# The last expert tile's rows added to the first group of the last stage in PSUM, and the first attention chunks in another order

### Which function is being tuned?

```python
# attention, for each step t
cur = np.einsum('bhd,bhe->bhde', u[None] * kt, vt)
y[:, :, t] = np.einsum('bhd,bhde->bhe', rt, state + cur)
state = wt[:, :, :, None] * state + np.einsum('bhd,bhe->bhde', kt, vt)
...
# experts, x is (3072, 384)
do_compute = x @ w_skip > 0
xc = x[do_compute]
e_idx = np.argmax(xc @ w_gate, axis=1)
...
h = np.maximum(xc[mask] @ w1[e], 0.0)
y[mask] = gate_w[mask, None] * (h @ w2[e])
...
out[do_compute] = xc + y
...
# last layer, x is the 3072 rows of out
h = x @ w_in
relu6 = np.clip(h + 3.0, 0.0, 6.0)
g = h * relu6 / 6.0
return g @ w_out
```

### What does the change do?

The product rows of the last tile no longer go through DRAM to reach the first group. The first group's rows are loaded once all tiles but the last have been scattered, and TensorE transposes them into PSUM without closing the sum. VectorE leaves gate times product in `delta`; ScalarE and VectorE split it into a high and a low part; and TensorE multiplies both by `in_group`, a 0/1 matrix that has a one where a row's place is a token of the first group, on top of the transposed rows. The sum with the kept rows moves from VectorE to GpSimd for all tiles, and its scatter of the last tile follows the first group's load. `in_group` is made in every tile by two comparisons of 128 x 512. Four more blocks of weights (3 to 6) may be loaded before the scatter has landed, the split of the first weight block stays ahead of the group's split and that of the second goes behind it, and each group's first product waits for one third of the split rows instead of for all.

At the start VectorE no longer fills the identity columns of `ew` (ScalarE does), waits for four constants only, takes the scans first, and copies `u` as soon as `u`'s own transfer is in; the gate's weights come in one transfer. GpSimd's zero rows are written after the first four chunks' products. The host pads `u_in` and `wg_in` to 128 rows. TensorE gets some more filling products in the beginning and in routing.

```diff
-            eng.wait_ge(plan, 1)
-            return eng.value_load(ntiles[0:1, 0:1], min_val=1, max_val=TILES)
+            eng.wait_ge(plan, 3)
+            return eng.value_load(ntiles[0:1, 0:1], min_val=2, max_val=TILES)
+
+        def ahead_of_last(eng):
+
+            eng.wait_ge(plan, 3)
+            return eng.value_load(ntiles[0:1, 1:2], min_val=1, max_val=TILES - 1)
...
@@ -397,30 +415,33 @@
                 load_w1(t + 1, expert(t + 1))
 
 
+            def load_group(g):
+                free(sp, tp_done, g * KD + (KD - 1), KD)
+                sp.dma_start(x_in[:], xb[bass.ds(g * GT, GT), :].rearrange("(a p) n -> p a n", p=P)).then_inc(xin_s, 16)
+
+            def store_group(g):
+                ready(sp, oa_done, g)
+                ready(sp, ov_done, g)
+                sp.dma_start(out[:, bass.ds(g * GT, GT)].rearrange("(a p) n -> p a n", p=P), o_sb).then_inc(o_out, 16)
+
+            sp.wait_ge(sc_out, ahead_of_last(sp) * (16 * SB) + 16)
+            sp.sem_inc(sp_turns, 1)
+            load_group(0)
             ready(sp, w1l_done, tiles * KD + (KD - 1))
             sp.wait_ge(gate_out, 16)
             sp.sem_inc(sp_turns, 1)
             for f in range(RAW):
                 load_block(f)
+            for i in range(SB):
+                sp.wait_ge(xg_in[i], tiles * 16 + 16)
+                sp.sem_inc(sp_turns, 1)
+            sp.wait_ge(gate_in, tiles * (16 * SB) + 16 * SB)
+            sp.sem_inc(sp_turns, 1)
+            for f in range(RAW, CLEAR):
+                load_block(f)
             sp.wait_ge(sc_out, tiles * (16 * SB) + 16)
             sp.sem_inc(sp_turns, 1)
-            for i in range(SB):
-                sp.wait_ge(xg_in[i], tiles * 16 + 2 * 16)
-                sp.sem_inc(sp_turns, 1)
-            sp.wait_ge(gate_in, tiles * (16 * SB) + 2 * 16 * SB)
-            sp.sem_inc(sp_turns, 1)
-
...
-            load_group(0)
-            for f in range(RAW, K2):
+            for f in range(CLEAR, K2):
                 load_block(f)
             with sp.Fori(0, GROUPS - 1) as g:
...
-            for x in (rp_done, rk_done):
+            for x in (rp_done, rk_done, yg_done):
                 pool.sem_inc(x, LEAD)
-            for t in (last1, ident[:], linit[0], linit[1], ew, u_d, before[:], zrow[:]):
+            for t in (last1, linit[0], linit[1]):
+                nc.gpsimd.memset(t, 0.0).then_inc(consts, 1)
+            pool.wait_ge(consts, CLEARED)
+            nc.gpsimd.memset(last1[:, :, P:Q], 1.0).then_inc(consts, 1)
...
-            pool.wait_ge(consts, CONSTS)
-            pool.dma_start(xa[N:N + 1, :], zrow[:]).then_inc(sc_out, 16)
-            pool.dma_start(gate_by_token[N:N + 1, :], zrow[:, 0:1]).then_inc(gate_zero, 16)
...
             whole(0, 0)
+            scaled(0, 0)
             whole(0, 1)
-            scaled(0, 0)
+            scaled(0, 1)
             whole(0, 2)
-            scaled(0, 1)
             whole(0, 3)
+            pool.wait_ge(consts, CONSTS)
+            pool.dma_start(xa[N:N + 1, :], zrow[:]).then_inc(sc_out, 16)
+            pool.dma_start(gate_by_token[N:N + 1, :], zrow[:, 0:1]).then_inc(gate_zero, 16)
             over_units(pool, step)
...
             pool.wait_ge(ecmp_done, 1)
-            nc.gpsimd.tensor_scalar(ntiles[:], tend[0:1, E - 1:E], 1.0 / SL, 1.0, ALU.mult, ALU.max).then_inc(past_done, 1)
+            nc.gpsimd.tensor_scalar(used[0:1], tend[0:1, E - 1:E], 1.0 / SL, 2.0, ALU.mult, ALU.max).then_inc(past_done, 1)
             nc.gpsimd.tensor_tensor(ecmp[0:1, 0:3, :], ecmp[0:1, 0:3, :], ecmp[0:1, 3:6, :], ALU.add).then_inc(past_done, 1)
             pool.wait_ge(past_done, 2)
+            nc.gpsimd.tensor_copy(ntiles[:, 0:1], used[0:1]).then_inc(plan, 1)
+            nc.gpsimd.tensor_scalar(ntiles[:, 1:2], used[0:1], -1.0, None, ALU.add).then_inc(plan, 1)
...
-            with pool.Fori(0, tiles) as t:
-
+            def places(t):
+
+                pool.wait_ge(sc_out, t * (16 * SB) + 16)
+                pool.sem_inc(turns, 1)
+                columns(to_col, t)
+
+            def sums(t):
+                for i in range(SB):
+                    ready(pool, delta_done, t * SB + i)
+                    pool.sem_inc(turns, 1)
+                    at = bass.ds((t % 2) * SB + i, 1)
+                    nc.gpsimd.tensor_tensor(yg[:, i:i + 1, :], delta[:, i:i + 1, :], x_keep[:, at, 0:DM], ALU.add).then_inc(yg_done, 1)
+
+            def scatter(t):
+                for i in range(SB):
+                    ready(pool, yg_done, t * SB + i)
+                    pool.sem_inc(turns, 1)
+                    pool.indirect_dma_start(out=xb[:, :], out_offset=bass.IndirectOffsetOnAxis(ap=to_col[i][:], axis=0),
+                                            in_=yg[:, i, :], in_offset=None, bounds_check=N - 1,
+                                            oob_is_err=False).then_inc(sc_out, 16)
+
+            last = ahead_of_last(pool)
+            with pool.Fori(0, last) as t:
+                places(t)
                 ready(pool, keep_done, t + 1)
                 pool.sem_inc(turns, 1)
                 ready(pool, gx_done, t + 1)
                 pool.sem_inc(turns, 1)
                 columns(from_col, t + 2)
-                pool.wait_ge(cols_done, t * (2 * SB) + SB)
+                pool.wait_ge(cols_done, t * (2 * SB) + 2 * SB)
                 pool.sem_inc(turns, 1)
                 gather([x[:] for x in from_col])
                 gather_gates([x[:] for x in from_col])
-                pool.wait_ge(sc_out, t * (16 * SB) + 16)
-                pool.sem_inc(turns, 1)
-                columns(to_col, t)
-                pool.wait_ge(cols_done, t * (2 * SB) + 2 * SB)
-                pool.sem_inc(turns, 1)
-                ready(pool, yg_done, t * SB + (SB - 1))
-                pool.sem_inc(turns, 1)
-                for i in range(SB):
-                    pool.indirect_dma_start(out=xb[:, :], out_offset=bass.IndirectOffsetOnAxis(ap=to_col[i][:], axis=0),
-                                            in_=yg[:, i, :], in_offset=None, bounds_check=N - 1,
-                                            oob_is_err=False).then_inc(sc_out, 16)
+                sums(t)
+                scatter(t)
+            places(last)
+            pool.wait_ge(cols_done, last * (2 * SB) + SB)
+            pool.sem_inc(turns, 1)
+            sums(last)
+            pool.wait_ge(xin_s, 16)
+            scatter(last)
...
-            dve.wait_ge(consts, SHAPED)
-            for q in range(2):
...
-            dve.wait_ge(consts, CONSTS)
+            dve.wait_ge(consts, SCANNED)
...
             decays(0, 0)
-            keys(0, 0)
             leading(0, 0)
             decays(0, 1)
+            dve.wait_ge(u_in_s, 16)
+            nc.vector.tensor_copy(u_sum, u_d.rearrange("p (a o) -> p a o", o=1).to_broadcast([P, PAIRS, HP2])).then_inc(u_sum_done, 1)
+            keys(0, 0)
+            leading(0, 1)
             keys(0, 1)
-            leading(0, 1)
-            dve.wait_ge(small_in, 96)
-            nc.vector.tensor_copy(u_sum, u_d.rearrange("p (a o) -> p a o", o=1).to_broadcast([P, PAIRS, HP2])).then_inc(u_sum_done, 1)
             diagonal(0, 0)
+            dve.wait_ge(consts, CONSTS)
             decays(0, 2)
...
+                dve.wait_ge(cols_done, t * (2 * SB) + SB)
+                for i in range(SB):
+                    nc.vector.tensor_tensor(in_group[:, i, :], to_col[i][:].bitcast(I32).to_broadcast([P, GT]), iota_p[:],
+                                            ALU.is_equal).then_inc(group_done, 1)
                 ready(dve, gy_done, t)
                 ready(dve, keep_done, t)
-                dve.wait_ge(sc_out, t * (16 * SB) + 16)
+                ready(dve, yg_done, t * SB + (-1))
                 for i in range(SB):
...
+                    nc.vector.tensor_scalar(delta[:, i, :], GY[i],
+                                            x_keep[:, bass.ds((t % 2) * SB + i, 1), DM:DM + 1].rearrange("p o n -> p (o n)"),
+                                            None, ALU.mult).then_inc(delta_done, 1)
+
+            for i in range(SB):
+                dve.wait_ge(dhi_done, i + 1)
+                nc.vector.tensor_tensor(d_lo[:, i, :], delta[:, i, :], d_hi[:, i, :].bitcast(F32), ALU.subtract).then_inc(dlo_done, 1)
+
+            def split_x(g, at=TP):
                 for k in range(KD):
                     ready(dve, xhi_done, g * KD + k)
-                    nc.vector.tensor_tensor(xT_lo[:, k, :], TP[k], xT_hi[:, k, :].bitcast(F32),
+                    nc.vector.tensor_tensor(xT_lo[:, k, :], at[k], xT_hi[:, k, :].bitcast(F32),
                                             ALU.subtract).then_inc(xlo_done, 1)
...
-            for f in range(AHEAD):
+            split_block(0)
+            split_x(0, TP_FIRST)
+            for f in range(1, AHEAD):
                 split_block(f)
-            split_x(0)
...
+            act.dma_start(u_d, u_in[:, :]).then_inc(u_in_s, 16)
+            act.wait_ge(w_in[0], 16)
```

(132 more changed lines are left out.)

12 lines of the change are left out of this document (removed).

### What did one profiled run look like?

One profiled execution on the slowest core, in us unless ns is written; L12 is line 12 of the kernel. 1 busy time (PEld: TensorE's weight loads), 2 busy tenths in 40 slices (PEclk: granted clock), 3 DMA queues, 4 the chain that ended last, 5 costly groups with the idle time before them and its releaser, 6 DMA issues.

```text
span 751.4 us, 13851 instructions
## 1 busy us (share of the span) xinstructions
PE 700.8 (93%) x4999; PEld 605.4 (81%) x4999; DVE 415.7 (55%) x590; ACT 287.6 (38%) x523; POOL 145.0 (19%) x190
## 2 busy tenths in 40 slices
PE   1899898979999999947999999999999999999997
PEld 1777777769999999946888888888888888888885
DVE  5899999974666767644654433433343343334332
ACT  0234242412555555533543333433243333334332
POOL 8344444212444444440000000000000000000000
PEclk9999999995999999987999999999999999999999
DMA  8788887126565555533430200200020010001001
GB/s 339 259 285 306 305 296 274 65 79 260 186 225 210 201 215 211 203 100 123 114 118 1 84 0 0 84 0 0 0 84 0 0 55 29 0 0 43 0 1 42
DMA packets 27789, 90.10 MB, mean 120 GB/s; under 512 B 4306, under 2 KB 13582, under 8 KB 22516
## 3 DMA queue, kind: packets, MB, share of 16 engines
q1 hardware_dynamic: 17232, 74.03, 27.9%
q10 hardware_dynamic: 7524, 9.47, 3.6%
q0 software_dynamic: 3008, 6.28, 2.5%
HBM read 73.26 MB, written 17.32 MB: 121 GB/s over the span
## 4 chain that ended last, share of the span: by engine, by line
PE 80%; DVE 9%; issue 4%; DMA 2%; POOL 2%; ACT 1%; ACTq 1%; POOLq 0%; DVEq 0%; SPq 0%
PE psum L1077 23%; PE psum L1079 23%; PE psum L1078 23%; PE psum L1013 3%; DVE attention L584 2%; DVE attention L603 2%; DVE attention L620 1%; PE psum L1052 1%; PE psum L1115 1%; DVE attention L611 1%; DMA attention<-wg_in_dram 1%; PE psum L962 1%; PE psum L972 1%; PE psum L1025 1%; PE psum L1073 1%
## 5 line engine op out<-in xcount | busy, mean ns | idle before, releaser
L785 DVE SCALAR_TENSOR_TENSOR last<-last,psum 128x512 f32<-128x512 f32 x96 | 66.0, 687 | 158.0 <-ACT last L915 158.0
L915 ACT ACTIVATE last<-psum,three 128x512 f32<-128x512 f32 x96 | 66.2, 689 | 155.5 <-PE psum L1079 155.5
L1077 PE MATMUL psum<-xT_hi,wm_hi 128*128 128x512 f32 x288 | 113.2, 393 | 1.6 <-DVE xT_lo L770 1.6
L1078 PE MATMUL psum<-xT_lo,wm_hi 128*128 128x512 f32 x288 | 112.7, 391 | 0.0
L1079 PE MATMUL psum<-xT_hi,wm_lo 128*128 128x512 f32 x288 | 112.5, 391 | 0.0
L1077 PE MATMUL psum<-g_hi,wm_hi 128*128 128x512 f32 x288 | 112.5, 391 | 0.0
L1079 PE MATMUL psum<-g_hi,wm_lo 128*128 128x512 f32 x288 | 112.2, 389 | 0.0
L1078 PE MATMUL psum<-g_lo,wm_hi 128*128 128x512 f32 x288 | 112.0, 389 | 0.0
L789 DVE TENSOR_TENSOR g_lo<-last,g_hi 128x512 fp32r<-128x512 f32 x96 | 66.5, 693 | 67.3 <-ACT g_hi L918 67.3
L918 ACT CAST g_hi<-last 128x512 fp32r<-128x512 f32 x96 | 59.7, 622 | 74.6 <-DVE last L785 74.6
L1077 PEld LDWEIGHTS psum<-xT_hi,wm_hi 128*128 128x128 f32 x288 | 54.4, 189 | 14.1 <-issue 2.9
(11 more groups left out here) (137 smaller groups left out, 1131.4 us busy)
## 6 DMA issues: line engine op xcount, KB each, us to landing
experts<-w_in_dram SPq DMA_DIRECT2D x17, 1536.0 KB, 6.7
attention<-wrkv_dram SPq DMA_DIRECT2D x24, 1024.0 KB, 7.1
attention<-wrkv_dram SPq DMA_DIRECT2D x24, 260.0 KB, 4.1
last<-wm_in_dram SPq DMA_DIRECT2D x16, 384.0 KB, 3.2
xa_dram<-attention ACTq DMA_DIRECT2D x24, 192.0 KB, 2.6
xb_dram<-attention ACTq DMA_DIRECT2D x24, 192.0 KB, 3.4
last<-xb_dram SPq DMA_DIRECT2D x6, 768.0 KB, 5.3
out_dram<-last SPq DMA_DIRECT2D x6, 768.0 KB, 3.8
```

The costliest lines, as they stand in the source:

```text
L785: nc.vector.scalar_tensor_tensor(out=g6[i], in0=rel[i], scalar=6.0, in1=FP[i], op0=ALU.min, op1=ALU.mult).then_inc(g6_done, 1)
L915: nc.scalar.activation(rel[i], FP[i], ACT.Relu, bias=three[:, 0:1]).then_inc(rel_done, 1)
L1077: pe.matmul(dst, a_hi, b_hi, start=first, stop=False)
L1078: pe.matmul(dst, a_hi, b_lo, start=False, stop=False)
```

### How fast was the old version?

| what | us |
|---|---|
| time, median of 3 (751.54 to 753.69) | 752.32 |
| profiled execution | 753.17 |
| its span | 751.4 |
| PE busy (93% of the span) | 700.8 |
| DVE busy (55%) | 415.7 |
| ACT busy (38%) | 287.6 |
| POOL busy (19%) | 145.0 |

### What did the forecast say?

Where the change acts, a chain of transfers was taken to bound the kernel, and TensorE the expert tiles. Sum: 752.3 - 12.6 - 1.5 + 0.5 - 4.0 = 734.7 us; predicted 734.5 us, between 731 and 740.

### Did it help?

Change in run time: -2.8%.

The changed kernel takes 731.79 us (median of four runs, 730.94 to 731.99), where the kernel before takes 752.74 us beside it. The ratio is 0.972 with a 95% interval of 0.9703 to 0.9737, a gain of 20.95 us. The profiled execution took 731.95 us, its span is 730.0 us.

The account below looks back on a forecast made before the run.

Parts of the forecast that it names:

- Up to the first product of the last stage: Boundary of experts and last stage: scatter, load and landing leave the path; first product near 333.0 instead of 345.6, gaining 12.6 us.
- The half microsecond that the forecast set aside: Loads of weight blocks and GpSimd's sums beside VectorE may cost 0.5 us.
- The clock behind the first product: Last stage's first products: TensorE stays busier, so eight products that took 0.43 instead of 0.23 us return about 1.5 us.
- The start of attention: Early `u` and scans ahead bring first masks from 21.84 to near 17.5; 4 us should last, less fuller transfer queues.
- fuller transfer queues: Start of attention: an unsized deduction from the 4 us expected to last.
- Routing: Routing, between attention and experts: nothing to 1 us expected from the filling products.
- The expert tiles: Expert stage: stays bound by TensorE; added comparisons and the longer way of the sums fit into 17.6 us a tile.
- The forecast's rival: Expert tiles: late GpSimd sums and places make eight tiles each wait over 2.4 us; about 755 us; slower given 0.02.

### Why the prediction came out as it did

The forecast was 734.5 us within 731 to 740, and the kernel took 731.79 us, in place of 752.74 us. The direction and the main cause were right. The gain was undersized by about 3 us, mostly in one step, routing (the sorting of tokens into tiles between attention and the experts). The steps below are measured in the two profiled executions, whose spans are 21.4 us apart.

The main cause is the way of the last tile's rows. Before, VectorE's sums, GpSimd's gathers and scatter, SyncE's load and its landing all lay between the last expert product and the first product of the last stage, 17.85 us from VectorE's start. Now the first group's rows, loaded once all other tiles are in DRAM, are transposed into PSUM while VectorE makes the product rows, and these are added to them by twelve products on TensorE, 6.01 us. With everything but this part in place the kernel took 743.81 us, 12.0 us more than the changed kernel, of a total gain of 20.95 us. What is shown is the gain of the whole part. Of the 17.85 us, 3.7 us passed between VectorE's last sum and GpSimd's scatter, behind gathers for a tile that does not exist; a kernel that only leaves these gathers out and keeps the way through DRAM was not run, so how much of the 12.0 us that alone would have given is open.

- **Up to the first product of the last stage: 12.6 us forecast, 11.84 us measured.** The forecast let the last product's rows take a way on the chip in place of scatter and load; that was right, and its size was 0.8 us off. The two subtractions that make the low parts were put at about 0.5 us each; they took 1.16 and 1.22 us, because GpSimd's sums of the same rows ran beside them. With those sums held back they took 0.56 us each, and the first product came 0.6 us earlier. The half microsecond that the forecast set aside for GpSimd's sums and the weight blocks was meant for this. The Trainium skill, SBUF — State Buffer, "Who interferes with whom", says that a VectorE instruction with both inputs in SBUF contends with a GpSimd instruction that reads SBUF, over a shared port; the two durations, 1.2 and 0.56 us, agree with it. The first group's load has little room: it was issued at 311.86 us in the changed kernel's profile, but with the old filling products at 317.43 us, and with GpSimd's sums held back at 316.35 us. The transposes then waited 0.92 and 0.82 us for it. With the old filling products it was 6.02 us from VectorE's start to the first product all the same.
- **The clock behind the first product: 1.5 us forecast, 1.93 us measured.** The forecast expected this much from eight products at half clock. Before, TensorE stood still for 13.9 us and then worked at a granted clock of 0.50 (1.2 GHz) through the transposes and the first eight products. In the changed kernel it has work all along but for gaps of 1.43 and 0.59 us, and is at 1.00 there. That the clock is the cause is shown by the kernel before with filling products in this wait: nothing else changed, its transposes took 1.53 in place of 2.82 us, the products followed each other every 0.23 us, and it took 747.88 us beside 751.31 us. Behind the first product this gave 1.55 of the 1.93 us; what gave the other 0.4 us is not shown. The Trainium skill, TensorE: Matmul & The Clock Gate, "What's actually happening", says that the clock is gated by how busy the array has been lately. In this run it agrees: 0.50 behind 13.9 us of standing still, and 1.00 with filling products in their place. The cost is not the same in each kernel: with the detour through DRAM kept but the new start and filling products in place, the transposes took 2.82 us, but the products behind them already ran at full clock in the profile, although the wait before the transposes was 13.1 us.
- **The start of attention: 4.0 us forecast, 4.97 us measured.** The forecast put the first masks at 17.5 us; they come at 17.17. It then took something off for fuller transfer queues, and none of that was seen: attention ends 4.97 us earlier. It named the early `u` and the scans together, and both count, though the copy of `u` itself had waited only 0.97 us for the gate's weights. With the early transfers but the old order the masks came at 20.34 us and the kernel took 734.24 us beside 751.23 us: 3.2 us of the masks' gain are the order, 1.5 us the rest of the new start.
- **Routing: "nothing to 1 us", and nothing in the sum; 2.57 us measured.** This is the step that failed. The forecast looked for a gain from the filling products alone. The profile of before shows TensorE at a granted clock of 0.50 from about 168 to 184 us, where it makes the tables and the first transposes of the experts, and the forecast did not price what a full clock would give there. In the changed kernel the first table's 24 products lie at clock 1.00, and the second's partly at 0.50. The filling products were the obvious cause, yet with the old ones put back the kernel took 732.65 us, only 0.9 us more, with intervals that overlap, and its second table was at full clock without them (3.28 us against 5.29 us before). From the start of that table to the first expert product it was 6.73 us, against 10.26 us before with the same filling products, so the stretch's length goes with the clock. What moves the clock there is not settled; in profiles of four kernels that share the new start in full it took 24.4 to 26.4 us from the start of routing to the first expert product, against 29.0 us before.
- **The expert tiles: no change forecast, 0.09 us measured.** They take 141.46 us in place of 141.55 us, and in this profile the added comparisons, the sums on GpSimd and the later gathers stayed off TensorE's path. In others they did not quite: with the old filling products TensorE waited 1.1 us in the later tiles for gathered rows, with GpSimd's sums held back 1.0 us, and the tiles took 143.7 and 144.1 us. The forecast's rival, that each of the eight tiles would wait over 2.4 us, did not come about.

### What carries over to other kernels?

Where a stage waits for the last piece of the one before to go out to DRAM and come back, load all that is ready early and add the last piece on the chip: here twelve products of 512 columns and one split took the place of scatter and load, 12 us of it on the path. Before that, look at what the engine that issues the last transfer does first: here it stood behind 3.7 us of gathers and copies. Price a stretch at a granted clock of 0.50 by what it would take at 1.00 whenever a change touches what TensorE does ahead of it. And look at which engine runs beside each short instruction on the new path: GpSimd's sums doubled two of them.

### What did the runs show of the hardware that was not expected?

- A VectorE subtraction of 128 x 384 fp32 with both inputs in SBUF took 0.56 us alone and 1.16 to 1.22 us beside GpSimd's additions of the same size.
- The clock fell once behind a short pause. With 112 filling products ahead TensorE was busy for 26.5 us without a break, the last 1.47 us of them with transposes, stood still for 1.94 us, and then had a granted clock of 0.50 for about 3 us. With 58 filling products ahead of the transposes and 7 behind them the pauses were 0.55 and 0.35 us, and it stayed at 1.00. Whether the pause alone does it, or the transposes have a part in it, these two runs do not tell.
- A filling product of plain fp32, 128 columns, goes as two instructions of 0.112 us each: 112 of them took 25.17 us.
